# Attention and two soft mixtures: the first expert weights issued from ScalarE's queue instead of SyncE's

## What was changed

The issue of the 24 pieces moves from SyncE's program to ScalarE's. There it stands behind the exponential of each of the first twelve rounds, two pieces each time; SyncE issues only q, k and V in the rounds.

```diff
         @block.sync
         def _(sp):
-            def load_piece(i):
-                e, c = i // DC, i % DC
-                sp.dma_start(ring[:, e, c * F1:(c + 1) * F1], w1[e, :, c * F1:(c + 1) * F1]).then_inc(w_first, 16)
-
             load_qk(0)
             load_qk(1)
             sp.dma_start(fixed[:], consts).then_inc(fixed_in, 16)
             load_v(0)
             load_v(1)
-            piece = 0
             for it in range(G):
                 if it + 2 < G:
                     load_qk(it + 2)
                 if it >= 2:
                     load_v(it)
-                for _ in range(2 - it % 2):
-                    load_piece(piece)
-                    piece += 1
...
         @block.scalar
         def _(act):
+            def load_piece(i):
+                e, c = i // DC, i % DC
+                act.dma_start(ring[:, e, c * F1:(c + 1) * F1], w1[e, :, c * F1:(c + 1) * F1]).then_inc(w_first, 16)
+
             for it in range(ITER):
...
                 if it < G:
                     act.wait_ge(shifted, it + 1)
                     act.activation(Z[:, it % 2], Z[:, it % 2], ACT.Exp, scale=float(D) ** -0.5).then_inc(exped, 1)
+                    if 2 * it < PIECES:
+                        load_piece(2 * it)
+                        load_piece(2 * it + 1)
```

## What the kernel has to compute

```python
# attention: 4 batches x 8 heads, 768 queries of 64; chunks of 32 queries see 8 memory keys + 56 neighbours
scores = scale * q_c @ concat(mem_k, k_ctx).T
a = softmax(scores)
out[:, :, c_start:c_end] = a @ concat(mem_v, v_ctx)
x = out as (3072, 512)
# soft mixture: 8 experts of 4 slots
logits = x @ phi                                   # 3072 x 32
slot_input = softmax(logits, axis=0).T @ x         # 32 x 512
slot_out[e] = relu(slot_input[e] @ w1[e]) @ w2[e]  # w1[e]: 512 x 1024, w2[e]: 1024 x 512
x = softmax(logits, axis=1) @ slot_out
# dense block
h = x @ w_in; solu = h * softmax(h)
return layer_norm(solu) * g_ln @ w_out
```

## The kernel as it stood

| what | value |
|---|---|
| time, median of 3 runs | 357.71 us (356.24 to 358.64) |
| the profiled execution's own time | 361.6 us |
| its span | 359.7 us |
| TensorE / VectorE / ScalarE / GpSimd busy, share of the span | 86% / 51% / 43% / 25% |
| DMA over the span | 70.13 MB, 195 GB/s, all but 0.3 MB on one queue |
| GpSimd's copy into kW, idle until q and k landed | 70.7 us in 15 waits |
| q and k: 16 loads, 784.0 KB each, from issue to landing | 6.3 us median |
| V: 16 loads, 780.0 KB each | 5.9 us median |
| pieces of w1: 24 loads, 512.0 KB each | 6.9 us median |
| weights after the rounds: wait for w_in on the chain that ended last | 14.33 us, from 164.71 us |

### Its profile

How to read it: one execution, slowest core, us unless ns; L and a number is a source line. 1 busy time by engine, 2 the same in 40 slices (tenths; PEclk the granted TensorE clock), 3 DMA queues, 4 the chain that set the end, 5 groups by cost and what they waited for, 6 DMA issues and landing times.

```text
span 359.7 us, 11177 instructions
## 1 busy us (share of the span) xinstructions
PE 307.6 (86%) x4588; PEld 224.7 (62%) x4588; DVE 182.2 (51%) x294; ACT 155.8 (43%) x264; POOL 90.1 (25%) x217
## 2 busy tenths in 40 slices
PE   1567798788687779999745999999999999999996
PEld 1355576476465432343214888888888888888884
DVE  0442455456363267000177677577577477567550
ACT  1212244344345421040065565655665665665551
POOL 4131111311310000000059433234224224224220
PEclk9999999989999979999886999999999999999999
DMA  7987799999989996999920001001100100100101
GB/s 307 367 278 268 259 324 416 415 340 353 417 293 328 394 432 251 430 355 368 406 93 0 31 31 53 34 29 45 42 29 37 50 29 29 58 29 29 58 29 60
DMA packets 14610, 70.13 MB, mean 195 GB/s; under 512 B 1536, under 2 KB 1664, under 8 KB 12928
## 3 DMA queue, kind: packets, MB, share of 16 engines
q1 hardware_dynamic: 14592, 69.87, 51.0%
HBM read 63.58 MB, written 6.29 MB: 194 GB/s over the span
## 4 chain that ended last, share of the span: by engine, by line
PE 73%; issue 10%; DMA 7%; DVE 4%; ACT 3%; POOL 2%; SPq 1%; POOLq 0%; DVEq 0%; ACTq 0%
PE psum L881 37%; PE psum L806 6%; PE psum L895 6%; PE psum L627 5%; DMA w_in_sb<-in_w_in_dram 4%; PE psum L666 4%; PE psum L708 3%; PE psum L651 3%; PE psum L865 3%; DMA qk<-in_qk_dram 2%; DMA fixed<-in_fixed_dram 2%; PE psum L635 2%; PE psum L688 2%; POOL kW L300 1%; PE psum L837 1%
## 5 line engine op out<-in xcount | busy, mean ns | idle before, releaser
L881 PE MATMUL psum<-Wh,utH 128*128 128x512 f32 x192 | 76.9, 401 | 1.4 <-DVE utL L575 1.4
L881 PE MATMUL psum<-Wl,utH 128*128 128x512 f32 x192 | 75.0, 390 | 0.0
L881 PE MATMUL psum<-Wh,utL 128*128 128x512 f32 x192 | 74.7, 389 | 0.0
L575 DVE TENSOR_TENSOR utL<-psum,utH 128x512 fp32r<-128x512 f32 x48 | 33.1, 691 | 54.4 <-ACT utH L440 54.4
L431 ACT ACTIVATE e_sb<-psum,negmax 128x1024 f32<-128x1024 f32 x24 | 26.8, 1117 | 36.4 <-DVE negmax L594 36.4
L881 PEld LDWEIGHTS psum<-Wh,utH 128*128 128x128 f32 x192 | 36.1, 188 | 8.8 <-DVE utL L575 2.2
L881 PEld LDWEIGHTS psum<-Wl,utH 128*128 128x128 f32 x192 | 36.0, 188 | 7.7
L881 PEld LDWEIGHTS psum<-Wh,utL 128*128 128x128 f32 x192 | 36.2, 188 | 6.7
L300 POOL COPY kW<-qk 128x1344 f32<-128x1344 f32 x16 | 20.9, 1307 | 77.1 <-DMA qk<-in_qk_dram 70.7
L462 DVE TENSOR_REDUCE nmax<-psum 128x12 f32<-128x768 f32 x16 | 15.3, 958 | 35.1 <-PE psum L627 35.1
L627 PE MATMUL psum<-kW,qk 64*32 64x64 f32 x1536 | 22.6, 259 | 12.3 <-DMA fixed<-in_fixed_dram 7.8
(11 more groups left out here) (117 smaller groups left out, 422.1 us busy)
## 6 DMA issues: line engine op xcount, KB each, us to landing
qk<-in_qk_dram SPq DMA_DIRECT2D x16, 784.0 KB, 6.3
vW<-in_v_dram SPq DMA_DIRECT2D x16, 780.0 KB, 5.9
ring<-in_w_dram SPq DMA_DIRECT2D x24, 512.0 KB, 6.9
slot<-in_w_dram SPq DMA_DIRECT2D x6, 2048.0 KB, 11.3
ring<-in_w_dram SPq DMA_DIRECT2D x3, 2048.0 KB, 11.1
out_dram<-o_sb SPq DMA_DIRECT2D x24, 256.0 KB, 2.0
slot<-in_w_dram SPq DMA_DIRECT2D x2, 1024.0 KB, 8.7
w_in_sb<-in_w_in_dram SPq DMA_DIRECT2D x2, 1024.0 KB, 13.2
```

The lines of the kernel that those rows point to most:

```text
L575: dve.tensor_tensor(utL[:, pp, cs, :].rearrange("p c t -> p (c t)"), psum[:, 4 + half, :], utH[:, pp, cs, :].bitcast(F32).rearrange("p c t ...
L881: last = pe.matmul(psum[:, 6 + p, :], a[:, p, c, :], w[:, c, :], start=(c == 0 and a is utH and w is Wh), stop=(c == FC2 - 1 and w is Wl))
```

## Measured

The edit cost 2.2% of the run time.

The changed kernel took 366.22 us (median of 4 runs, 363.76 to 371.25) against 358.17 us of the kernel before (4 runs, 356.24 to 364.21): ratio 1.022, 95% interval 1.013 to 1.031. Slower, where 355 us was forecast. Run once more it took 366.25 us, ratio 1.028 (1.016 to 1.040). The ratios leave out executions that lay over 1.5% above the fastest of the same kernel, which in that second session were nine of the 14 of the kernel before (355.8 to 368.4 us); by the medians of all executions there, 366.25 and 362.43 us, the ratio is 1.011. So the changed kernel is slower, and by how much between 1% and 3% is less certain than the intervals say.

What follows compares the result with a forecast made beforehand. Delivery of q and k from 16 nearly full DMA engines was taken to bound the rounds. 6 us gained in the late rounds less 3 us lost in the early ones, net about 3 us: 355 us, range 348 to 361.

Steps and rivals of the forecast that it cites:

- Without pieces a late round needs 1.6 MB: Last four rounds: without pieces TensorE's 5.4 us sets the round, about 1.5 us less in each, 6 us gained.
- The early rounds get 3.1 MB more: First twelve rounds: 8 us of added transfer, partly taken up by idle DMA time from 27 to 54 us; 3 us lost.
- The rest shifts with their end: Everything behind the rounds: moves with the rounds' end, with no gain or loss of its own in the sum.
- the slack: ScalarE's copy of PT ends at 49.70, its product starts at 51.42: 1.7 us, so the added issues should be mostly hidden.
- This rival: Early rounds: pieces take q and k's bandwidth, issues outrun slack, 0.7 us in each of twelve; 362 us; slower given 0.22.
- a pair of issues took up to 1.60 us on SyncE: Reading of SyncE's queue used to size the two issues added to ScalarE behind an exponential in each early round.

## Review

### Why the prediction was wrong

The main cause is the schedule, not the queue: two pieces in each of the first twelve rounds in place of two and one over all sixteen. With that schedule and the pieces left on SyncE's queue the kernel took 366.3 us (ratio 1.021), as with the whole change; with the pieces on ScalarE's queue in the old rhythm it took 359.8 us (ratio 1.003). The schedule brings nothing in the late rounds. In the traces its loss falls about equally into two stages: against the old rhythm on ScalarE's queue the changed kernel reached the first dense product 4.3 us later (184.91 and 180.61 us) and took 3.8 us longer from there (178.6 and 174.8 us).

- *"Without pieces a late round needs 1.6 MB, 4.1 us at 389 GB/s, so TensorE's 5.4 us sets it: about 1.5 us less in each of four, 6 us gained."* This is the step that failed: the last four rounds, freed of their pieces, were to run at TensorE's pace and win 6 us, and they won nothing. They took 25.2 us after (from 82.02 us to 107.21 us) and 25.0 us before (from 81.26 to 106.23). The rounds read for this sum, 6.5 us each for the early ones and 7.3 us for two of the late ones, do not stand for all four. The last two already took 5.5 and 4.8 us with their pieces, and did not move. Round 13 took 8.2 us without pieces of its own and 8.0 us with them: its q and k, issued at 82.02 us, landed only 9.5 us later (9.4 us before); the pieces of the crowded rounds had been issued up to 85.4 us. The room in the DMA queue was real and went unused: the engines' share fell from 0.90 to 0.62 between 100 and 120 us. The next weights did not take it, since the first of them, behind the last load of V in SyncE's program, went out at 111.6 us, as before (111.1 us).
- *"The early rounds get 3.1 MB more, 8 us at 389 GB/s if nothing were idle; [...] so I estimate 3 us lost there."* About right in kind: the scores of the first twelve rounds ended 0.8, 0.3 and 2.9 us later than the 81.3 us of the kernel before in three traces that had the whole change, and 4.9 us later with the schedule on SyncE's queue, where TensorE's clock was also at half from 19 to 52 us. The idle DMA time of the early rounds did take up much of it.
- *"The rest shifts with their end."* Wrong, and the sum had no term for it. In both traces of the changed kernel TensorE's clock fell to half within 1 us of the first dense product and stayed there for 17 us, in that of the schedule alone for 14 us; in the traces of the kernel before and of the old rhythm on ScalarE's queue it fell 3 us behind that product and stayed for 7 us. The dense tiles then took 177.6 to 178.9 us in place of 174.8. That this stretch costs time is shown: 41 unread products in TensorE's waits kept the clock up, and the changed kernel went from 366.2 to 362.2 us. How the schedule makes the stretch longer is not shown. TensorE waits again and again for weights and for VectorE from about 170 us to the first long product (191 to 199 us) in all of these kernels, and none of the runs varied these waits by themselves. The traces differ already around the last weights (173 to 186 us), where the clock was at half for 7 us in the three with the schedule and for 3 us in the two without it. The Trainium skill says of the clock that "the default state is throttled, and activity releases the throttle" (TensorE: Matmul & The Clock Gate, What's actually happening). The trace agrees in kind: 0.50 from 185 to 200 us without the added products, 1.00 with them.
- *"The pieces, now in flight beside q and k instead of in line, take their bandwidth in every early round and ScalarE's issues outrun the slack, [...] 362 us."* This rival had the side right and not the mechanism. Beside q and k, but in the old rhythm, the pieces cost nothing that can be told (up to 1% is not excluded), and q and k landed in 6.4 us. That a pair of issues took up to 1.60 us on SyncE was a misreading, the longest took 2.07 us, at 41.06 us; on ScalarE the longest took 1.89 us. In the round that was read for the slack, ScalarE's copy of PT was ready 1.7 us ahead of its product, as in the kernel before. The Trainium skill has it that transfers started by different engines run on the same 16 DMA engines, and that several issuers save only the time of issuing (DMA: Bandwidth & Descriptors, Issuing engines are not separate DMA queues); the ratio of 1.003 agrees.

Open: of the 4.9 us that remain between the kernel before and the changed one when both have the added products, a share of the second queue can't be excluded, since the old rhythm on ScalarE's queue with these products took 359.7 us, between the two (357.3 and 362.2 us). The schedule on SyncE's queue was not run with these products. And of the loss ahead of the dense tiles the runs show that it comes with the schedule, not by which wait.

### What to carry to other kernels

Before moving transfers out of a stretch, read how long each of its rounds takes and what ends its waits: rounds that already run at the compute's pace give nothing back, and bandwidth freed where nothing else may start is lost (here 38% of the DMA engines' time from 100 to 120 us). A mean over unlike rounds hides this. And look at the first stage behind the change in which TensorE works little: a kernel can arrive there at the same time and still lose some microseconds to its clock (here 3.8 us).

### What the runs showed of the hardware that was not expected

Work that nobody needs can make a kernel faster. 41 products that nobody reads, put into TensorE's waits ahead of the dense tiles and in the first of them, kept the clock at 1.00 from 185 to 200 us (0.50 without them) and took the changed kernel from 366.2 to 362.2 us. In the kernel before, whose stretch at the half clock was 7 us and not 17, a gain from the same products is not shown: 357.6 us on average with them, 358.6 us for the lowest four of 13 executions without.

TensorE also stops in the middle of a sequence of products without a wait that the profile shows. From the chain of waits, the products with V of the first pair of heads, after and then before the change:

```profile
17.59 0.78 PE psum L665 x47
18.37 4.06 issue
22.44 0.91 PE psum L665 x41
```

```profile
19.10 0.78 PE psum L666 x53
19.88 1.55 issue
21.43 0.91 PE psum L666 x41
```

After the change TensorE came to this place 1.5 us earlier and went on 1.0 us later, so the stop grew from 1.55 to 4.06 us. The DMA queues of the changed kernel from 20 to 24 us hold one small transfer of instructions among the data:

```profile
q10 hardware_dynamic: 234, 0.85, 54.8%
q1 hardware_dynamic: 129, 0.75, 45.7%
q8 instruction: 1, 0.02, 1.5%
```

It was moved at 20.2 us, 2.3 us before TensorE went on. Before the change such a transfer was moved at 19.2 us, 2.2 us before TensorE went on, and in the traces of all eight runs the distance at this place is 2.2 to 2.5 us. So TensorE very likely waits there for its instructions; no run varied their transfer. The stop does not explain the loss: with the pieces on ScalarE's queue in the old rhythm, where nothing was lost, it lasted 4.64 us.
